# An mLSTM scan feeding two gated MLP blocks in one kernel: another order for the weight pieces, decay tiles and splits of the first chunk

## The edit

In chunk 0 the decay tiles of quads 2, 3 and 4 of chunk 1 get a place of their own (`x_raw`) and are loaded ahead of the weight pieces; the pieces 3 to 16 are loaded and split later or in other places, with 10, 11 and 12 loaded behind the attention's loads and split in step 0 of the second block; pieces 4 and 9 are split by GpSimd. Piece 2 is loaded one quad later. The output gates of chunk 1, which use `x_raw`, come later. The first load of `w1o_raw` is cut in two, and TensorE's first product comes ahead of its mask matmul. VectorE weighs a chunk's first quad a step earlier, and in the last chunk it makes two copies that ScalarE made.

```diff
-        early_loads = [[], [], [], [0], [], [1], [2], []]
+        early_loads = [[], [], [], [0], [], [1], [], [2]]
         early_hi = [[], [], [], [], [], [0], [1], [2]]
         early_lo = [[], [], [], [], [], [], [0], [1]]
-        loads_beside = [[], [3, 4, 5], [6], [7], [8], [9], [10], [11]]
-        loads_behind = [12, 13, 14, 15, 16]
-        hi_beside1 = [[3], [4, 5], [6], [7], [8], [9], [10], [11]]
-        hi_beside2 = [[12], [13, 14], [15], [16], [], []]
-        lo_beside1 = [[], [3, 4], [5, 6], [7], [8], [9], [10], []]
-        lo_beside2 = [[11], [], [15], [], [], []]
-        pool_behind = [12, 13, 14, 16]
-        pool_pieces = pool_behind
+        loads_beside = [[3], [4, 5], [], [], [6], [7], [8], [9]]
+        loads_behind = [10, 11, 12, 13, 14, 15, 16]
+        hi_beside1 = [[], [3], [4, 5], [], [], [6], [7], [8, 9]]
+        hi_beside2 = [[10, 11, 12], [13], [14, 15], [16], [], []]
+        lo_beside1 = [[], [3], [5], [], [], [6], [7], [8]]
+        lo_beside2 = [[10, 11], [], [15], [], [], []]
+        pool_within = [4]
+        pool_behind = [9, 12, 13, 14, 16]
+        pool_pieces = pool_within + pool_behind
...
+        def aside(c, k):
+            return isinstance(c, int) and c == 1 and 2 <= k <= 4
...
         def decay(c, k):
-            return decay0[:, k - 2, :] if isinstance(c, int) and c == 0 and k >= 2 else decay_s[:, k % 2, :]
+            if isinstance(c, int) and c == 0 and k >= 2:
+                return decay0[:, k - 2, :]
+            return x_raw[:, k - 2, :] if aside(c, k) else decay_s[:, k % 2, :]
...
             def load_decay(c, k):
-                landed = decay_in[k] if isinstance(c, int) and c == 0 else quad_in[k % 2]
+                landed = decay_in[k] if aside(c, k) or isinstance(c, int) and c == 0 else quad_in[k % 2]
+                if aside(c, k):
+                    sp.wait_ge(s["turned"], 3)
                 sp.dma_start(decay(c, k), phi_d[c, k].partition_broadcast(P)).then_inc(landed, 16)
...
             def load_quad(c, k):
-                n = quad(c, k)
-                wait(sp, s["weighted"], n - 1)
-                load_decay(c, k)
+                if not aside(c, k):
+                    wait(sp, s["weighted"], quad(c, k - 4 if isinstance(c, int) and c == 1 and k in (5, 6) else k - 2) + 1)
+                    load_decay(c, k)
...
             def bring_gates(c):
+                if isinstance(c, int) and c == 1:
+                    sp.wait_ge(s["weighted"], quad(1, 4) + 1)
...
                     load_values(c + 1, k)
-                    if first:
-                        for n in loads_beside[k]:
-                            load_piece(n)
                 if first:
+                    for k in range(2):
+                        load_fading(c + 1, k)
+                    load_decay(c + 1, 2)
+                    for n in loads_beside[0]:
+                        load_piece(n)
                     stack_state(c)
                     load_stack(c + 1, 2)
-                for k in range(2):
-                    load_fading(c + 1, k)
+                    load_decay(c + 1, 3)
+                    for n in loads_beside[1]:
+                        load_piece(n)
+                else:
+                    for k in range(2):
+                        load_fading(c + 1, k)
...
                     load_quad(c + 1, k)
+                    if first and k == 2:
+                        load_decay(c + 1, 4)
...
-                    if k == QUADS - 1:
+                    if k == QUADS - 1 and not first:
                         bring_gates(c + 1)
...
-                if first:
-                    for n in loads_behind[:2]:
-                        load_piece(n)
                 ship(c + 1, QUADS - 3)
                 load_fading(c + 1, QUADS - 1)
+                if first:
+                    load_piece(loads_behind[0])
+                    bring_gates(c + 1)
                 ship(c + 1, QUADS - 2)
+                if first:
+                    load_piece(loads_behind[1])
                 ship(c + 1, QUADS - 1)
                 if first:
                     for n in loads_behind[2:]:
                         load_piece(n)
...
# GpSimd
+                if k == 3:
+                    for n in pool_within:
+                        piece_lo(pool, n)
             for n in pool_behind:
                 piece_lo(pool, n)
...
# TensorE
+            product_step(0, 0)
             pe.wait_ge(s["mask_r"], 2)
             mm(acc[1][:], ident_r[:], causal_r[:].unsqueeze(1).broadcast_to([P, HQ, L]), True, False)
-            product_step(0, 0)
...
# ScalarE
-            act.dma_start(w1o_raw[:, 0:W3_TILES, :], wout_rows[:, 0:W3_TILES, :]).then_inc(wout_in[0], 16)
+            for k in range(W3_TILES):
+                act.dma_start(w1o_raw[:, k, :], wout_rows[:, k, :]).then_inc(wout_in[0] if k == 0 else s["w3_second"], 16)
...
-                act.wait_ge(s["acc_full"], 4 * c + 1)
-                copy(left[0:REM, :], acc[2][REM:P, :])
-                copy(left[REM:P, :], acc[2][0:REM, :]).then_inc(s["rem_tmp"], 1)
                 if not final(c):
+                    act.wait_ge(s["acc_full"], 4 * c + 1)
+                    copy(left[0:REM, :], acc[2][REM:P, :])
+                    copy(left[REM:P, :], acc[2][0:REM, :]).then_inc(s["rem_tmp"], 1)
...
# VectorE
-                    if more and i >= 1:
+                    if more and i >= 2:
                         weigh(c + 1, i - 1)
...
-                    if more and i == 0 and not final(c + 1):
-                        chunk_factors(c + 1)
+                    if more and i == 0:
+                        if not final(c + 1):
+                            chunk_factors(c + 1)
+                        weigh(c + 1, 0)
                     hidden_lo(c, i)
...
                 if final(c):
-                    x1_lo(0)
+                    dve.wait_ge(s["acc_full"], 4 * c + 1)
+                    dve.tensor_copy(left[0:REM, :], acc[2][REM:P, :])
+                    dve.tensor_copy(left[REM:P, :], acc[2][0:REM, :]).then_inc(s["rem_tmp"], 1)
...
-                for u in range(1 if final(c) else 0, 3):
+                for u in range(3):
                     x1_lo(u)
```

More of the change, by code:

```diff
@@ L331, in final, with decay_loaded @@
             return isinstance(c, int) and c == CHUNKS - 1
+        def aside(c, k):
+            return isinstance(c, int) and c == 1 and 2 <= k <= 4
+        def decay_loaded(c, k):
+            past = not isinstance(c, int) or c > 1 or k > 4
+            return once_loaded(c, k) - (16 * (2 - k % 2) if past else 0)
         def once_loaded(c, k):
@@ L671, in mask @@
                     pool.wait_ge(decay_in[k], 16)
+                elif aside(c, k):
+                    pool.wait_ge(decay_in[k], 32)
                 else:
-                    pool.wait_ge(quad_in[slot], once_loaded(c, k))
+                    pool.wait_ge(quad_in[slot], decay_loaded(c, k))
                 d4 = decay(c, k).rearrange("p (h t) -> p h t", t=L)
@@ L943, in product_step @@
                 if t == 0 and j == 1:
-                    pe.wait_ge(s["w3_second"], 16)
+                    pe.wait_ge(s["w3_second"], 32)
                 for i in range(4):
@@ L1181, in w1_high @@
                 act.wait_ge(wout_in[t], 16)
+                if t == 0:
+                    act.wait_ge(s["w3_second"], 32)
                 ks = slice(t * W3_TILES, (t + 1) * W3_TILES)
```

## The computation

```python
def _attn_ref(q, k, v, i_gate, f_gate, o_gate):
    for t in range(S):
        m_new = np.maximum(f_gate[:, :, t] + m, i_gate[:, :, t])
        f_stab = np.exp(f_gate[:, :, t] + m - m_new)
        i_stab = np.exp(i_gate[:, :, t] - m_new)
        C = f_stab[..., None, None] * C + i_stab[..., None, None] * np.einsum('bhd,bhe->bhde', vt, kt)
        n = f_stab[:, :, None] * n + i_stab[:, :, None] * kt
        h_tilde = np.einsum('bhde,bhe->bhd', C, qt)
        denom = np.maximum(np.abs(np.einsum('bhd,bhd->bh', n, qt)), 1.0)
        y[:, :, t] = sigmoid(o_gate[:, :, t]) * h_tilde / denom

def reference(**kwargs):
    x = attn_out.transpose(0, 2, 1, 3).reshape(3072, 320)
    x = ((x @ w1) * (x @ w2)) @ w3 @ w_out                            # first block, inner width 1024
    return np.maximum(np.maximum(x @ w1b, x @ w2b), x @ w3b) @ w_outb   # second block, inner width 768
```

## Where the time went without the edit

| what | value |
| --- | --- |
| time, median of 3 (lowest to highest) | 677.11 us (676.27 to 679.93) |
| the profiled execution, its time and its span | 680.58 us, 678.9 us |
| TensorE matmul (PE) busy | 662.4 us, 98% |
| VectorE (DVE), ScalarE (ACT), GpSimd (POOL) busy | 424.4, 291.8, 122.0 us |
| mean granted TensorE clock | 0.992 of full speed |
| granted clock at 40 to 60 us and at 80 to 100 us | 0.83 and 0.91; elsewhere 1.00 |
| PE busy of 20 us at 80 to 100 us | 16.84 us |
| load of a 512 KB weight piece `w_raw`, median from issue to landing | 5.1 us |
| longest waits of PE | 3.1 us (DMA of `qk_s`), 3.0 us (DVE `sc_s`), 1.5 us (first instruction) |

### Profiler output for the unedited kernel

The page is one execution under the profiler, slowest core; times in us unless marked ns, Lnnn a source line. Parts: engine busy times, 40 slices in busy tenths (PEclk is TensorE's granted clock), DMA queues, the critical chain, the costliest instruction groups (busy, mean ns, idle before and its releaser), DMA issues.

```text
span 678.9 us, 10855 instructions
## 1 busy us (share of the span) xinstructions
PE 662.4 (98%) x3427; PEld 547.0 (81%) x3427; DVE 424.4 (63%) x690; ACT 291.8 (43%) x587; POOL 122.0 (18%) x163
## 2 busy tenths in 40 slices
PE   8989989999999999999999999999999999999997
PEld 6789767788888888888888888888888888888785
DVE  7568888766678755667755667754668745422423
ACT  1675655543555432545432545532545522322311
POOL 4443133133132102032102032101031000000000
PEclk9998989999999999999999999999999999999999
DMA  7887766547366226355316255317255211100001
GB/s 223 269 248 207 182 168 180 150 120 204 103 150 154 83 75 178 91 156 144 91 61 189 82 154 146 97 49 192 79 150 145 85 58 43 39 1 0 1 1 39
DMA packets 54453, 81.21 MB, mean 120 GB/s; under 512 B 6138, under 2 KB 29882, under 8 KB 54418
## 3 DMA queue, kind: packets, MB, share of 16 engines
q1 hardware_dynamic: 53906, 80.06, 42.4%
q10 hardware_dynamic: 512, 0.70, 0.3%
HBM read 69.96 MB, written 7.55 MB: 114 GB/s over the span
## 4 chain that ended last, share of the span: by engine, by line
PE 83%; DMA 6%; issue 4%; DVE 3%; ACT 2%; POOL 1%; SPq 1%; DVEq 0%; POOLq 0%; ACTq 0%
PE ring L720 51%; PE acc L720 22%; PE ybank L720 5%; PE sbank L720 3%; DMA stage<-in_wmax 2%; PE tbank L720 2%; DMA qk_s<-in_qkT 1%; DMA w1o_raw<-in_wout 1%; DMA phi_d<-g_phi 1%; DMA decay_s<-phi_d 1%; POOL decay_s L675 1%; DMA g_i<-in_ig 0%; DVE sc_s L1318 0%; ACT decay_s L1071 0%; DVE mx_lo L383 0%
## 5 line engine op out<-in xcount | busy, mean ns | idle before, releaser
L720 PE MATMUL ring<-x1T,mx_hi 128*128 128x512 f32 x432 | 151.5, 391 | 1.1 <-ACT x1T L1059 0.6
L720 PE MATMUL ring<-xT,ab_hi 128*128 128x512 f32 x384 | 138.5, 401 | 0.0
L1059 ACT ACTIVATE gm<-hid 128x512 fp32r<-128x512 f32 x84 | 53.1, 632 | 182.6 <-DVE hid L1439 114.3
L1420 DVE TENSOR_TENSOR gm<-hid,gm 128x512 fp32r<-128x512 f32 x84 | 73.7, 878 | 65.7 <-ACT gm L1059 65.7
L675 POOL TENSOR_TENSOR decay_s<-decay_s,causal 128x512 f32<-128x512 f32 x41 | 56.7, 1383 | 239.5 <-DMA decay_s<-phi_d 230.6
L720 PE MATMUL acc<-gm,wp 128*128 128x512 f32 x384 | 98.9, 400 | 0.4 <-DVE gm L1420 0.4
L720 PEld LDWEIGHTS ring<-x1T,mx_hi 128*128 128x128 f32 x432 | 81.1, 188 | 19.6 <-ACT left L1059 1.1
L1059 ACT ACTIVATE left<-ring 128x512 f32<-128x512 f32 x84 | 50.0, 595 | 89.7 <-PE ring L720 89.7
L720 PEld LDWEIGHTS acc<-gm,wp 128*128 128x128 f32 x384 | 71.4, 189 | 16.5 <-issue 0.5
L720 PE MATMUL ring<-x1T,mx_lo 128*128 128x512 f32 x216 | 84.1, 390 | 0.0
L720 PEld LDWEIGHTS ring<-xT,ab_hi 128*128 128x128 f32 x384 | 72.2, 188 | 14.4 <-DVE hid L1427 0.3
(11 more groups left out here) (174 smaller groups left out, 940.2 us busy)
## 6 DMA issues: line engine op xcount, KB each, us to landing
qk_s<-in_qkT SPq DMA_DIRECT2D x40, 480.0 KB, 7.0
decay_s<-phi_d SPq DMA_DIRECT2D x41, 256.0 KB, 4.1
vn_s<-in_vn SPq DMA_DIRECT2D x48, 84.0 KB, 4.5
w_raw<-in_w3T SPq DMA_DIRECT2D x7, 512.0 KB, 5.1
e_s<-e_d SPq DMA_DIRECT2D x40, 82.0 KB
y_d<-y_t SPq DMA_DIRECT2D x40, 80.0 KB
out_y<-stage SPq DMA_DIRECT2D x11, 256.0 KB, 2.2
xT<-r_d SPq DMA_DIRECT2D x35, 80.0 KB
```

The costliest lines, as they stand in the source:

```text
L720: return pe.matmul(o, l, r, start=start, stop=stop)
L1059: return act.activation(o, i, ACT.Copy)
L1420: dve.tensor_tensor(gm[:, i % 2, 1, :], hid[:, i % 2, :], f32(gm[:, i % 2, 0, :]), ALU.subtract).then_inc(s["gm_ok"], 1)
```

## On the chip

The kernel needs nearly the same time, 0.38% more.

| | kernel before | changed kernel |
| --- | --- | --- |
| median of 20 executions each (lowest to highest) | 677.28 us (675.07 to 681.11) | 679.29 us (677.04 to 685.84) |
| ratio, 95% interval | | 1.0038 (1.002 to 1.0057), so 2.6 us (1.4 to 3.9) slower |
| profiled execution, its time and span | 680.58 us, 678.9 us | 677.04 us, 675.3 us |
| mean granted clock in it | 0.992 | 0.996 |

What follows compares the result with a forecast made beforehand. TensorE was taken to bound nearly the whole span, so only its gaps in chunk 0 counted. 677.1 - 7.1 + 5.2 = 675.2 us; predicted 675.0 us, range 670.0 to 679.5 us.

Steps and rivals of the forecast that it cites:

- these 4.8 us: First block, late decay tile of quad 2: 3.03 us of PE idle and 1.8 us of lower clock, claimed to go.
- Fewer splits by VectorE: First block: VectorE loses the splits of pieces 4, 9 and 10, so small PE gaps shrink, about 1.5 us gained.
- The start and the last chunk: Outside the first block, at the program's start and in the last chunk: a gain of perhaps 0.8 us.
- Issued at about 137 and landing 4 us later: Piece 12, behind the last quad's store: ScalarE's `left` copy moves to about 144 us, PE idle 3 us.
- 1.7 us of lower clock: Behind the 3 us idle that piece 12 causes: a lower granted clock, about 1.7 us lost.
- what comes later still: Pieces 13 to 16 come later and hold back the loads for chunk 1: 0.5 us lost.
- forecast of 5.2 us: The loss as summed: 3 us idle for piece 12, about 1.7 us lower clock, 0.5 us for later pieces.

## Review

### Why the prediction was wrong

Forecast was 675.0 us as the sum of a gain of 7.1 us and a loss of about 5 us. Measured was a loss of 2.6 us (ratio 1.0038, 1.002 to 1.0057). The main cause is that weight pieces are brought and split later, 10 to 12 around the start of the second block and 13 to 16 behind them. This makes the second block of chunk 0 longer by 4.2 to 4.9 us: PE took 49.0 to 49.3 us for it in all seven profiles of kernels with the pieces 6 to 16 late, and 44.0 to 44.8 us in all seven with these pieces in their old places. With the pieces 6 to 16 alone put back, the changed kernel took 677.4 us, ratio 1.0004, against 1.0041. With the pieces late but the decay tiles left in their old buffers it took 680.4 us, ratio 1.0056 (1.0035 to 1.0077), against 1.0001 (0.9976 to 1.0027) for the kernel that has only the parts at the start, in the last chunk and in the early weighing. That is 2.5 and 3.7 us net of what the first block gains when the pieces leave it. Loading piece 12 alone one store earlier gave the second block 2 us back in a profile (47.0 us); timed it was 1.5 us, within the noise. The gain that was to pay for this loss was sought in the first block, and there it did not come: 66.3, 66.8 and 68.2 us in three profiles of the changed kernel, 67.4 and 67.1 us in two of the kernel before, where 6.3 us less (4.8 and 1.5) had been forecast.

- **"With the tile in its own place and ahead of the pieces, these 4.8 us go." This is the step that failed.** The gap of 3.03 us at the late decay tile went, with its lower clock, and gaps of 3.3, 4.1 and 4.1 us came in three profiles at the state copies, which PE's first product of a quad's rows with the state (the first attend) reads, with the clock at half speed behind them (granted 0.50 at 74 to 76 us). The forecast followed one load and left out what else PE waits for in the same 15 us. In the kernel before, PE reached the first attend 6.0 us after the last state copy was issued and did not wait. With everything behind them held back the copies still landed 6.4 us after their last issue, and in the kernel with only the change's parts at the start and the end PE waited 0.26 us for them: they had no slack. Before, their first issue came 0.3 us ahead of PE's first product of the block; the change puts the wait for a tile's buffer, the tile and piece 3 directly ahead of them, and it came 1.7 to 1.9 us behind that product. PE then stood ready 3.7 to 3.8 us after the last issue, and the copies landed 7.1 to 7.9 us after it. What is issued behind the copies delays them too: with the tiles in their old buffers their first issue came 0.2 us behind that product, yet they landed 9.7 us after the last one and the gap was 4.40 us. The Trainium skill's page "DMA: Bandwidth & Descriptors", section "Why a DMA increments its semaphore by 16 and not by 1", says that a DMA counts as landed only when every engine that takes part in it has written its share. The trace agrees: for the last 4 us the 16 engines were busy for a share of 0.06 to 0.07 only, and PE stood.
- **The gap moves with every order.** With the state copies first, PE waited 5.9 us for VectorE, which waited for piece 3; with the copies, the tile and its rows first and the pieces' splits later, it waited 5.4 us for the values of quad 2 and 3.1 us for the split of piece 4 (684.5 us). With the tiles right behind the copies and the pieces 3 to 16 at their old places the kernel took 675.3 us, ratio 0.9981 (0.9961 to 1.0001). So the best order tried had 1.3 us of the 4.8 us, 2.6 us at the end of its interval, and even that may be due to piece 2, which is loaded later in it too. With seven eighths of pieces 3 to 5 left out of the loads the changed kernel came to 0.9997, so their traffic is part of it, but 2.96 us of the gap stayed.
- **Fewer splits by VectorE, "about 1.5 us".** The small gaps in the rest of the first block were 0.75, 0.69 and 0.43 us. They are 0.42, 0.36, 0.32 and 0.61 us in the first profile after, 0.2 us less in all, 0.6 us less in the second, and in the third one gap of 1.91 us stands in their place. Against the kernel before the term was too large by a factor of two or more. That the block is relieved is so all the same: with the pieces 6 to 16 put back into it, it took 70.1 us, 1.9 to 3.8 us more than in the changed kernel.
- **"The start and the last chunk give perhaps 0.8 us."** With these parts alone the kernel took 677.2 us, ratio 1.0001; nothing can be seen, though the interval would hide up to 1.6 us. The profiles do show the last chunk's part: from the first product of chunk 1 to the end it is 501.6 to 501.7 us after and 502.5 and 502.6 us before. For the start the term was too small, because it had nothing for piece 2, which is now loaded behind the rows of a quad and not ahead of them. The wait for these rows fell from 3.06 and 1.95 us to 0.49 us or less, the granted clock at 40 to 60 us rose from 0.83 and 0.91 to 1.00, and the first block began 3.4 to 7.0 us earlier. It began at 61.9 to 64.6 us in the three profiles with piece 2 in its old place and at 57.5 to 60.9 us in the fourteen with piece 2 later. No run changes piece 2 alone, so this cause is likely and not shown.
- **"Issued at about 137 and landing 4 us later" (piece 12).** Right in its mechanism: ScalarE was held by the piece, `left` came late, and PE stood. The size: 1.83 us instead of 3, since the piece landed in 3.6 us and was issued earlier in the block. The forecast's 1.7 us of lower clock came in some executions only: matmuls at 0.63 us behind a gap of 1.89 us in one kernel, at 0.39 us behind gaps of 1.83 and 2.08 us in the changed one. The Trainium skill's page "TensorE: Matmul & The Clock Gate", section "Part 1: The HAM clock gate", says that one and the same kernel shows a different number of slow matmuls from run to run at its start. For a gap inside a kernel the trace agrees: in two profiles of the changed kernel gaps of 4.11 and 4.08 us at the state copies left a granted clock of 0.91 and of 0.83 at 60 to 80 us.
- **"0.5 us" for what comes later still.** Two more gaps of 0.80 and 1.23 us, both for VectorE: it splits pieces 10 and 11 there and then waits 3.3 us for `n_all`, whose load stands behind pieces 13 to 16 in the queue. Together the second block has 3.9 us of gaps, and it is 4.2 to 4.9 us longer, close to the forecast of 5.2 us.

So the loss was forecast about right, and the outcome turned on the first block: 6.3 us forecast there, none measured. The 2.6 us of the outcome are less than the loss of the second block because the start, which had next to nothing in the forecast, gave something back. The two profiles nearest to the medians (677.97 us before, 679.28 us after) show the sum: start 3.4 us less, first block 1.1 us more, second block 4.5 us more, the rest 0.8 us less, 1.4 us slower in all. What stays open is which transfer holds the state copies, how much of the start's gain is there in the median execution, and whether the 1.3 us of the best order are real.

### What to carry to other kernels

Where several loads must land in one short stretch, taking the one that comes last out of the chain is worth only the distance to the next one. Before counting a gap as gained, look at every wait of that stretch and ask how much slack each has; one with no idle time before it has not shown any slack. Compare two kernels by the time between the same points of the program, not by the gaps alone: here that told a gain at the start, a loss in the second block and nothing between, which the total and the list of waits did not. And a piece of work moved out of a crowded stretch needs a place where the engine that does it is not next on PE's chain: a copy on ScalarE ahead of the one that frees a buffer can pass the lateness of its load on to PE (1.57 us of waiting on ScalarE, 1.83 us on PE here).

### What had not been expected of the hardware

- Six copies of 105 KB within SBUF take 5.1 us to issue and 6.4 us more to land with nothing behind them, while the DMA engines are busy for a share of 0.06 to 0.07 in the last 4 us. A 480 KB load, issued where they were busy for a share of 0.20 (128 to 130 us of the changed kernel), landed in 3.6 us.
- Matmuls behind a gap of 1.89 us ran at half clock (0.63 us each, granted 0.50 at 142 to 144 us) in the kernel with the state copies first; behind gaps of 1.83 and 2.08 us they ran at full clock (0.39 us) in the changed kernel. For the changed kernel the mean clock of the executions was 0.9935 and for the kernel before 0.9956 on the same chip, by estimate 1.4 us of the 2.4 us between their means. So a gap may cost more in the median than the profile of a fast execution shows.
- A profile of a single execution can point the wrong way: 675.3 us of span after against 678.9 us before, with medians of 679.3 and 677.3 us.
